# Token routing in a fused attention and mixture-of-experts kernel: token list stored in rows, gathers and table moved to the experts' block

### What is the reference?

```python
scores = 1/8 * q @ k.T                                  # batch 4, 8 heads, 576 tokens, 64 wide
scores = where(scores >= max(scores) - tau, scores, -1e9)
x = (softmax(scores) @ v)                               # -> (2304, 512)

logits = x @ w_gate                                     # (2304, 8)
expert = argmax(logits, axis=1)
gate_w = softmax(logits)[arange(N), expert]
for e in range(8):                                      # w1 512x1024, w2 1024x512
    mask = expert == e
    out[mask] = gate_w[mask, None] * (relu(x[mask] @ w1[e]) @ w2[e])

return ((out @ w_a) * (out @ w_b)) @ w_out              # 512 -> 1536 -> 512
```

### What does the change do?

The four stores of the last twin's rows are issued by SyncE at the start of the routing instead of the end of attention. The routing computes the list of places a second time in transposed form (`place_rows`, 21 rows of 128), and the list goes to DRAM from there, from the experts' block, in rows of 128 numbers. The digits of the token numbers are multiplied by GpSimd, not VectorE. The table of windows (about 25 small steps of VectorE) and the gathers of the first window stand in the experts' block; readers of the table wait for a semaphore.

```diff
 # attention, sync
-                    if isend(t):
-                        store_heads(t)
 # routing, sync
-                sp.wait_ge(s_places, 2)
-                sp.dma_start(places_dram.rearrange("(h q) o -> q h o", q=P), places[:, :].unsqueeze(2),
-                             allow_slow_non_contiguous=True).then_inc(s_stored, 16)
+                store_rows(sp, x_tok, xr, s_xr, TWINS - 1)
 # routing, tensor
+                pe.wait_ge(s_digits, 1)
                 for t in range(TB):
...
                 last.then_inc(s_inv, 1)
+                for t in range(TB):
+                    for v in range(2):
+                        last = nc.tensor.matmul(place_rows_ps[:, :], digits[:, t, v, :], lanes[:, t, :],
+                                                start=(t == 0 and v == 0), stop=(t == TB - 1 and v == 1))
+                last.then_inc(s_inv, 1)
 # routing, vector
-                nc.vector.tensor_tensor(
-                    digits[:, :, :, :], high[:, :, :].unsqueeze(2).broadcast_to([P, TB, 2, TB]),
...
                 dve.wait_ge(s_inv, 1)
-                nc.vector.tensor_copy(places[:, 0:TB], place_ps[:, :]).then_inc(s_places, 1)
-                limit = consts[0:1, C_WIN:C_WIN + E * WMAX].rearrange("p (e w) -> p e w", e=E)
...
+                nc.vector.tensor_copy(places[:, :], place_ps[:, :])
+                dve.wait_ge(s_inv, 2)
+                nc.vector.tensor_copy(place_rows[:, :], place_rows_ps[:, :])
 # routing, gpsimd
-                pool.wait_ge(s_places, 2)
-                pool.wait_ge(s_xr, 16 * 4 * TWINS)
-                for r in range(GROUPS):
...
+                nc.gpsimd.memset(digits[:, :, :, :], 0.0).then_inc(s_clear, 1)
+                pool.wait_ge(s_clear, 1)
+                pool.wait_ge(s_high, 1)
+                nc.gpsimd.tensor_tensor(
+                    digits[:, :, :, 0:TB], high[:, :, :].unsqueeze(2).broadcast_to([P, TB, 2, TB]),
...
 # feed_forward, windows() of PE, ACT and DVE
+            eng.wait_ge(s_table, 1)
 # feed_forward, sync
+                sp.dma_start(places_dram.rearrange("(h q) o -> h (q o)", q=P), kept["place_rows"][:, :]).then_inc(s_stored, 16)
                 sp.dma_start(w_raw[:, 0:8, :], io["w"][1, :, 0:8]).then_inc(s_raw1, 16)
+                sp.wait_ge(s_table, 1)
                 sp.wait_ge(s_stored, 16)
 # feed_forward, vector
+                expert_table()
                 x_lo(0, range(KD))
 # feed_forward, gpsimd
+                pool.wait_ge(s_xr, 16 * 4 * TWINS)
+                gather_rows(places)
+                pool.wait_ge(s_table, 1)
                 gather(1)
```

More of the change, by code:

```diff
@@ L91, in unit_of, with store_rows @@
     return weights[:, 8:16, (d - 4) * P:(d - 3) * P]
+def store_rows(eng, x_tok, xr, s_xr, t):
+    m, col = t // 4, t % 4 * P
+    for i in range(2):
+        x = x_tok[:, bass.ds(m * (UNITS * DM) + i * DM + col, 6 * DM + P)]
+        x = bass.AP(x.tensor, x.offset, [list(x.ap[0]), [2 * DM, CH], [1, P]])
+        eng.dma_start(xr[bass.ds((2 * m + i) * S, CH * P), bass.ds(col, P)]
+                      .rearrange("(c q) d -> q c d", q=P), x).then_inc(s_xr, 16)
+        eng.dma_start(xr[bass.ds((2 * m + i) * S + CH * P, D), bass.ds(col, P)],
+                      x_tok[i * D:(i + 1) * D, bass.ds(m * (UNITS * DM) + 8 * DM + col, P)]).then_inc(s_xr, 16)
 def attention(nc, io, x_tok, head_logits, logits, consts, rules, s_const, w_raw, early_hi, early_lo, splits, xr, s_xr):
@@ L228, in store_heads @@
                     sp.sem_inc(s_sturn, 1)
[L229 to L237, removed]
+                    store_rows(sp, x_tok, xr, s_xr, t)
                 def twin(t):
@@ L682, in _, with routing @@
                 run(dve, twin)
-def routing(nc, logits, consts, rules, w_raw, w_hi, splits, xr, s_xr, places_dram, places, kept, table, window_at,
-            rows, s_rows, s_stored):
+def routing(nc, x_tok, logits, consts, rules, w_raw, w_hi, splits, xr, s_xr, places, kept):
     s_raw1, s_raw2, s_whi, s_wlo1, s_wlo2 = splits
-    lanes, high, ex, begins, exists = (kept[k] for k in ("lane_hot", "high_hot", "gate_exp", "begins", "exists"))
+    lanes, high, ex, count, firsts, place_rows = (kept[k] for k in ("lane_hot", "high_hot", "gate_exp", "expert_count",
+                                                                    "expert_first", "place_rows"))
     with ExitStack() as ctx:
@@ L699, in routing @@
         rank_ps = psum("rank_ps", [P, 2, TB, E])
-        place_ps = psum("place_ps", [P, TB])
+        place_ps = psum("place_ps", [P, COLS])
+        place_rows_ps = psum("place_rows_ps", [COLS, P])
         buf("kept_for_later", [P, KEPT])
@@ L715, in routing @@
         lo = buf("pos_low", [P, TB], BF16)
[L716 to L721, removed]
+        digits = buf("token_digits", [P, TB, 2, COLS], BF16)
         s_ones = sem("ones_ready")
@@ L728, in routing @@
         s_inv = sem("places_inverted")
-        s_places = sem("places_ready")
+        s_clear = sem("digits_cleared")
+        s_low = sem("pos_low_ready")
+        s_high = sem("high_hot_ready")
+        s_digits = sem("token_digits_ready")
         s_dve = sem("vector_steps")
@@ L794, in _ @@
                 nc.vector.memset(before[:, :, :], 1.0)
-                nc.vector.memset(places[:, TB:COLS], 0).then_inc(s_places, 1)
                 dve.wait_ge(s_rank, 1)
@@ L812, in _ @@
                 step(nc.vector.tensor_reduce(hi[:, :], above[:, :, :], AX.X, ALU.add))
-                nc.vector.scalar_tensor_tensor(lo[:, :], hi[:, :], -float(P), pos[:, :], ALU.mult, ALU.add)
-                step(nc.vector.tensor_tensor(high[:, :, :], over_blocks(R_HIGH, TB).broadcast_to([P, TB, TB]),
-                                             over_columns(hi[:, :]), ALU.is_equal))
-                nc.vector.tensor_tensor(
-                    digits[:, :, :, :], high[:, :, :].unsqueeze(2).broadcast_to([P, TB, 2, TB]),
-                    rules[:, R_DIGITS:R_DIGITS + 2 * TB].rearrange("q (t v) -> q t v", v=2).unsqueeze(3)
-                    .broadcast_to([P, TB, 2, TB]), ALU.mult)
-                for t in range(0, TB, 6):
+                nc.vector.scalar_tensor_tensor(lo[:, :], hi[:, :], -float(P), pos[:, :],
+                                               ALU.mult, ALU.add).then_inc(s_low, 1)
+                nc.vector.tensor_tensor(high[:, :, :], over_blocks(R_HIGH, TB).broadcast_to([P, TB, TB]),
+                                        over_columns(hi[:, :]), ALU.is_equal).then_inc(s_high, 1)
+                dve.wait_ge(s_low, 1)
+                for t in (0, 6, 12):
                     nc.vector.tensor_tensor(
@@ L823, in _ @@
                         lo[:, t:t + 6].unsqueeze(2).broadcast_to([P, 6, P]), ALU.is_equal).then_inc(s_lane, 1)
+                nc.vector.tensor_tensor(count[:, :], upto[0:1, :, TB - 1], before[0:1, :, 0], ALU.subtract)
+                nc.vector.tensor_copy(firsts[:, :], before[0:1, :, 0])
                 dve.wait_ge(s_inv, 1)
-                nc.vector.tensor_copy(places[:, 0:TB], place_ps[:, :]).then_inc(s_places, 1)
-                limit = consts[0:1, C_WIN:C_WIN + E * WMAX].rearrange("p (e w) -> p e w", e=E)
@@ L862, in _, with feed_forward @@
                 nc.gpsimd.memset(ones[:, :], 1.0).then_inc(s_ones, 1)
-                pool.wait_ge(s_places, 2)
-                pool.wait_ge(s_xr, 16 * 4 * TWINS)
-                for r in range(GROUPS):
[L866 to L873, removed]
-                 next_places, table, window_at, rows, s_rows, s_stored, out):
+                nc.gpsimd.memset(digits[:, :, :, :], 0.0).then_inc(s_clear, 1)
[3 more added lines that the diff above has]
+                    digits[:, :, :, 0:TB], high[:, :, :].unsqueeze(2).broadcast_to([P, TB, 2, TB]),
+                    rules[:, R_DIGITS:R_DIGITS + 2 * TB].rearrange("q (t v) -> q t v", v=2).unsqueeze(3)
+                    .broadcast_to([P, TB, 2, TB]), ALU.mult).then_inc(s_digits, 1)
+def feed_forward(nc, io, work_at, raw_at, consts, rules, w_raw, w_hi, w_lo, splits, xr, s_xr, yT, places_dram, places,
+                 kept, next_places, table, window_at, rows, s_rows, out):
     s_raw1, s_raw2, s_whi, s_wlo1, s_wlo2 = splits
@@ L937, in feed_forward @@
         s_next = sem("next_places_loaded")
+        s_stored = sem("ordered_tokens_stored")
+        s_table = sem("expert_table_ready")
+        s_dve = sem("table_steps")
         s_sturn = sem("sync_turn2")
@@ L1280, in tile, with step, expert_table @@
                                     split_lo(E + 2, d - 8, 2)
+                steps = [0]
+                def step(instruction):
+                    steps[0] += 1
+                    instruction.then_inc(s_dve, 1)
+                    dve.wait_ge(s_dve, steps[0])
+                def expert_table():
+                    count, firsts, begins, exists, wins, over, size, of_size = (
+                        kept[k] for k in ("expert_count", "expert_first", "begins", "exists", "windows", "size_exceeded",
```

(57 more changed lines are left out.)

### Where does the old version spend its time?

One profiled execution on the slowest core, in us unless ns is written; L12 is line 12 of the kernel. 1 busy time (PEld: TensorE's weight loads), 2 busy tenths in 40 slices (PEclk: granted clock), 3 DMA queues, 4 the chain that ended last, 5 costly groups with the idle time before them and its releaser, 6 DMA issues.

```text
span 1083.7 us, 19028 instructions
## 1 busy us (share of the span) xinstructions
PE 995.1 (92%) x6776; PEld 875.9 (81%) x6777; DVE 479.9 (44%) x992; ACT 441.2 (41%) x782; POOL 300.2 (28%) x210
## 2 busy tenths in 40 slices
PE   4999999999941999899989899999999999999996
PEld 3666666666730999899989899999999999999995
DVE  6888888888841234443434433212212212222211
ACT  5877777777820245444434442112112121121110
POOL 4444534454411704555444530000100100100101
PEclk9999999999975899999999999999999999999998
DMA  4121323132506435444555540001000000000000
GB/s 177 64 90 69 115 97 110 55 129 84 200 22 65 154 114 191 167 147 160 192 201 201 211 146 30 2 29 30 30 1 30 29 0 29 29 0 0 30 1 29
DMA packets 39062, 93.75 MB, mean 87 GB/s; under 512 B 11960, under 2 KB 29112, under 8 KB 34416
## 3 DMA queue, kind: packets, MB, share of 16 engines
q1 hardware_dynamic: 25680, 54.41, 14.3%
q0 software_dynamic: 8160, 32.72, 9.6%
q10 hardware_dynamic: 5184, 6.10, 1.6%
HBM read 78.49 MB, written 14.72 MB: 86 GB/s over the span
## 4 chain that ended last, share of the span: by engine, by line
PE 57%; issue 3%; DVE 3%; DMA 2%; ACTq 1%; ACT 1%; SPq 0%; POOL 0%; DVEq 0%; POOLq 0%
PE bank L1004 14%; PE bank L1006 14%; PE bank L1005 14%; PE bank L1127 5%; PE bank L1129 5%; PE bank L1128 4%; DVE weights_lo L1228 1%; PE bank L1062 1%; DMA tile_y<-ordered_yT 1%; DMA rows<-token_rows,next_window_tokens 1%; ACTq L959 1%; DVE h_lo L1240 0%; ACT h_hi L1171 0%; DMA next_window_tokens<-ordered_tokens 0%; ACTq L1188 0%
## 5 line engine op out<-in xcount | busy, mean ns | idle before, releaser
L1004 PE MATMUL bank<-tile_y_hi,weights_hi 128*128 128x384 f32 x576 | 194.2, 337 | 3.2 <-DVE tile_y_lo L1252 3.2
L1005 PE MATMUL bank<-tile_y_lo,weights_hi 128*128 128x384 f32 x576 | 194.3, 337 | 0.0
L1006 PE MATMUL bank<-tile_y_hi,weights_lo 128*128 128x384 f32 x576 | 194.1, 337 | 0.0
L1267 DVE TENSOR_TENSOR ab<-bank,a_sb 128x384 f32<-128x384 f32 x72 | 40.1, 557 | 301.8 <-ACT a_sb L1200 301.8
L1200 ACT COPY a_sb<-bank 128x384 f32<-128x384 f32 x72 | 34.5, 479 | 318.4 <-PE bank L1006 318.4
L1392 POOL DMA_INDIRECT out<-out_sb,token_at x18 | 17.7, 982 | 396.6 <-DVE out_sb L1260 340.7
L484 ACT ACTIVATE exp<-scores,negmax_tau 128x576 f32<-128x576 f32 x144 | 103.3, 744 | 47.6 <-DVE negmax_tau L580 46.7
L580 DVE TENSOR_REDUCE negmax_tau<-scores 128x1 f32<-128x576 f32 x144 | 105.1, 755 | 21.8 <-PE scores L334 20.6
L1004 PEld LDWEIGHTS bank<-tile_y_hi,weights_hi 128*128 128x128 f32 x576 | 108.5, 188 | 6.0 <-DVE tile_y_lo L1252 3.3
L273 POOL TENSOR_TENSOR qk_lo<-raw_qk,qk_hi 128x704 fp32r<-128x704 f32 (+2 forms) x45 | 74.8, 1663 | 138.6 <-ACT qk_hi L505 138.6
L1005 PEld LDWEIGHTS bank<-tile_y_lo,weights_hi 128*128 128x128 f32 x576 | 108.6, 188 | 3.2
(11 more groups left out here) (178 smaller groups left out, 1950.5 us busy)
## 6 DMA issues: line engine op xcount, KB each, us to landing
weights_raw<-in_w SPq DMA_DIRECT2D x10, 2048.0 KB, 8.8
weights_raw<-in_w POOLq DMA_DIRECT2D x10, 2048.0 KB, 7.8
raw_qk<-in_qk SPq DMA_DIRECT2D x15, 1040.0 KB, 5.1
values<-in_vg SPq DMA_DIRECT2D x16, 392.0 KB, 3.2
tile_y<-ordered_yT SPq DMA_DIRECT2D x6, 768.0 KB, 4.7
token_rows<-work SPq DMA_DIRECT2D x16, 256.0 KB, 2.5
ordered_yT<-y ACTq DMA_DIRECT2D x7, 540.0 KB, 4.2
ordered_yT<-y ACTq DMA_DIRECT2D x2, 684.0 KB, 4.6
```

The source lines that it names most:

```text
L1004: nc.tensor.matmul(out, wh, ah, start=first, stop=False)
L1005: nc.tensor.matmul(out, wh, al, start=False, stop=False)
L1006: return nc.tensor.matmul(out, wl, ah, start=False, stop=last)
L1267: nc.vector.tensor_tensor(g[f % 2][:, :], b_ps[f % 2], a_sb[f % 2][:, :], ALU.mult).then_inc(s_g, 1)
```

### What were the times without the change?

| what | before |
|---|---|
| median of three runs | 1082.52 us (1080.64 to 1084.88) |
| the profiled execution's own time | 1085.32 us |
| its span, first to last instruction | 1083.7 us |
| PE busy | 995.1 us (92%) |
| DVE / ACT / POOL busy | 479.9 / 441.2 / 300.2 us |
| mean granted TensorE clock | 0.972 of full speed |
| 2 MB `weights_raw` load by SyncE, median issue to landing | 8.8 us |
| attention / routing / experts and dense layer begin | 0 / 314.2 / 348.0 us |

### What was predicted before the run?

Bound by the gathers, slowed by the single-number store, and the block boundary behind them. Earlier routing and faster landing, less added matmuls, put transposes near 338 to 340 us; 8 to 10 us reach the end: 1073.5 us, between 1067.5 and 1079.5.

### Faster or slower?

The kernel now needs 0.76% less time.

The changed kernel takes 1074.59 us (median, 1073.31 to 1075.62) beside 1082.51 us of the kernel before: a ratio of 0.9924, 95% interval 0.9907 to 0.9941. In a second comparison, with more runs of both, it took 1074.99 us beside 1078.32 us: 0.9963, interval 0.9946 to 0.9980.

What follows compares the result with a forecast made beforehand.

Steps and rivals of the forecast that it cites:

- the store of the token list: Beside the first window's gathers: 10.5 KB of single numbers, taking 16.4 us, slows the gathers; rows of 128 avoid this.
- Where TensorE starts: First transposes of the experts' block, released by the gathers: near 338 to 340 us instead of 348.06.
- routing 1.7 us earlier: Start of routing: without SyncE's four store issues ahead of it, VectorE begins near 312.5 us instead of 314.21.
- 2 to 4 us for the added matmuls: End of routing: 36 wider matmuls and one copy lose an estimated 2 to 4 us.
- the experts' block from 326 us: After routing: the experts' block starts near 326 us, before the gathers, whose three issues then take 4 us.
- gathers landing in 4 to 9 us: First window's gathers: landing takes 4 to 9 us, perhaps more beside the 2 MB weight load sharing the queues.
- The digits on GpSimd: In routing: GpSimd multiplies the token digits in parallel with VectorE, gaining about 0.8 us.
- the wait of about 1 us for the second gather: Before the second window's transposes: TensorE's wait of about 1 us should go or stay.
- Behind it TensorE is busy to the end, so the 8 to 10 us reach the end: After the second gather's wait: TensorE has no idle time left, so the full 8 to 10 us shorten the kernel.
- forecast 1073.5 us: Whole kernel: 1073.5 us, between 1067.5 and 1079.5; faster by over 0.5% has a chance of 0.80.
- the earlier start of the experts' block: After routing: the experts' block starts before the gathers, near 326 us, instead of only when they are in.

### Why was the prediction right, and which step failed?

The main cause is the store of the token list. One number at a time it made some 2,688 packets beside the gathers of the first window, and the last gather landed 19.4 us after its issue; beside a store of 21 rows it landed in 9.1 us. Put back alone into the changed kernel, the store of single numbers brought the first transposes from 339.9 to 353.2 us and the time to 1087.45 us, slower than the kernel before. Rows of 128 alone, put into the kernel before, gave 1071.49 us beside 1077.29 us, a gain as large as that of the whole change. Held back until the gathers had landed, the same store left them 6.9 us. The prediction named this and was right.

- Where TensorE starts: forecast 338 to 340 us instead of 348.06, measured 339.94 us. The prediction's own terms add up to 334 to 339 us, and it forecast about their upper end. The terms: routing 1.7 us earlier (1.8 measured, and 2 us lost again with the stores put back into attention); 2 to 4 us for the added matmuls (4.01 us); the experts' block from 326 us (327.2); gathers landing in 4 to 9 us (9.1).
- The digits on GpSimd were to gain 0.8 us. They gained nothing: GpSimd took 1.85 us for them, where VectorE had taken 0.83 us. VectorE's steps beside them (`lane_hot`) took 3.76 us instead of 2.69 us, and from VectorE's first step to the copy of the list the routing takes 10.3 us, 10.2 before.
- The prediction left open whether the wait of about 1 us for the second gather would go. It went. The second window's transposes start 9.9 us earlier.
- "Behind it TensorE is busy to the end, so the 8 to 10 us reach the end" is the step that failed. The second window's transposes start 9.9 us earlier, but in the comparison with more runs only 3.3 us reached the end. The 36 added matmuls lengthen TensorE's program, and at the first change of expert it stands 4.34 us instead of 0.41 us, waiting for nothing that the profile shows; 22 matmuls at a granted clock of 0.50 cost 2.2 us more. With these matmuls alone in the kernel before the time rose by 3.9 us, to 1.0031 (1.0017 to 1.0046). That the stall is a load of instructions is argued from one more such load beside it, not shown.
- The balance doesn't close. On average over the traces, the kernels with the added matmuls take 5.1 us more for the window with the stall and 3.0 us less two windows later, where TensorE waits for VectorE in the kernel before. In the first pair of traces the change is still 10.0 us ahead when the dense layer's first copy starts (607.23 us, 617.25 us in the kernel before); beside the other two traces of the kernel before (611.45 and 614.47 us) it is 4.2 and 7.2 us ahead. How much of the way from 9.9 to 3.3 us the stall explains stays open.
- That the first comparison came within 1.1 us of the forecast 1073.5 us owes something to chance. The forecast was worked out from 1082.5 us, and the kernel before took 1077.3 to 1078.3 us in three later comparisons, where a gain of 9 us would have given some 1069 us and not 1075 us. The experts' loop took between 243.8 and 249.1 us in three traces of the kernel before and 245.2 and 248.9 us in two of the change, and nothing that was run explains this.
- The prediction counted the earlier start of the experts' block as a gain. It is a cost: the gathers wait for the transposed list, which they don't need, and then land beside the weight load, 9.1 us after the last issue instead of 7.0 us. With gathers and table put back into the routing the kernel took 1068.91 us, 0.9913 of the kernel before, where the change stood at 0.9963 beside the same runs.

### What carries over to other kernels?

A tiny transfer can be the expensive one: count its packets, not its bytes, and look at what lands beside it. When work is moved to a later block, look at what its inputs already had and what it now waits for. And a gain read at one place isn't a gain at the end until the next change of loop or block has been looked at in the new trace, because here 36 matmuls, added where TensorE stood idle, brought a stall into a later stretch.

### What did the runs show of the hardware that was not expected?

- The block's end waited for GpSimd's indirect transfers to land (with the gathers back in the routing the last was issued until 328.4 us, and the next block began at 334.3 us), but not for a plain store from SyncE: with the store held until the gathers had landed, the next block began when it was 0.8 us old.
- 36 matmuls added in a stretch where TensorE was idle anyway cost the kernel 3.9 us. Its trace shows a stall of 4.79 us more than 70 us later, at the first change of expert, with an extra instruction load beside it and the lower clock behind it.
- Small packets slow large ones too: with the store of single numbers right ahead of it the 2 MB weight load took 22.6 us instead of 8.3 us, and the DMA engines, 0.8 to 0.9 busy, moved 43 to 78 GB/s.
